# A fused attention and two-MoE kernel: order of weight loads, gate parts and w2 splits changed around the first routed tile

## What was changed

- SyncE loads the first two w_top pieces after the remaining w_soft pieces; before, they went ahead of them.
- TensorE runs the second gate part ahead of the rank product, and the third ahead of reading the tile bounds; it runs nine filling matmuls more in three places of the soft MoE's second group.
- ScalarE stores the coefficient rows after its one-hot copy; it splits the first half of expert 0 ahead of `g_out(0)`, and splits the second half of expert 0 and the first half of expert 1 ahead of the first tile.
- The other one-hot product goes from VectorE to GpSimd; GpSimd gives up its half of the high split and takes over the low split of the first half.
- The first two gathers run one after the other on one semaphore, and wait for both index lists.

The diff, without the lines that only rename or add semaphores:

```diff
@@ -545,25 +545,20 @@
             sp.wait_ge(soft_sum, 2)
             load_ahead(sp, 3)
 
-            def load_w1t(e, x):
-                at_ = (e // 4) * WH + x * DC * BANK
-                sp.dma_start(wslots[e % 4][:, at_:at_ + DC * BANK], w_top[e][:, x * DC * BANK:(x + 1) * DC * BANK]) \
-                    .then_inc(w1t_in[e][x], 16)
-
-            sp.wait_ge(h1_ps, 1)
-            for e in range(2):
-                load_w1t(e, 0)
             for q in range(1, 4):
                 sp.wait_ge(h1_ps if q < 2 else y1_ps, q % 2 + 1)
                 for s in range(4):
                     load(sp, s, w_soft[4 + s], q)
 
-            for e in range(2, 4):
-                load_w1t(e, 0)
-            for half, x in ((0, 1), (1, 0), (1, 1)):
-                sp.wait_ge(y1_ps if half else h1_ps, 3 + x)
-                for e in range(4 * half, 4 * half + 4):
-                    load_w1t(e, x)
+            for half in range(2):
+                for x in range(2):
+                    if (half, x) != (0, 0):
+                        sp.wait_ge(y1_ps if half else h1_ps, 3 + x)
+                    for s in range(4):
+                        at_ = half * WH + x * DC * BANK
+                        sp.dma_start(wslots[s][:, at_:at_ + DC * BANK],
+                                     w_top[4 * half + s][:, x * DC * BANK:(x + 1) * DC * BANK]) \
+                            .then_inc(w1t_in[4 * half + s][x], 16)
             sp.wait_ge(g_ps, 2)
             for e in range(4):
                 load_w2t(sp, e)
@@ -845,7 +840,7 @@
                             pe.wait_ge(ahead_in[s], 16)
                         else:
                             pe.wait_ge(w_in[s][x], 16 * g + 16)
-                            if g == 1 and s in (1, 2):
+                            if g == 1 and s < 3:
                                 unread(7, 9)
                     for c in range(DC):
                         for s in range(4):
@@ -918,19 +913,19 @@
                     last.then_inc(g_rep, 1)
 
             g_part(0, 0)
+            g_part(0, 1)
 
             pe.wait_ge(st, 4)
             r_hot = rt[8].rearrange("p t e -> p (t e)")
             nc.tensor.matmul(bank(B_Y, TT * E), tri, r_hot, start=True, stop=True)
             nc.tensor.matmul(bank(B_Y, TT * E, TT * E), ones, r_hot, start=True, stop=True).then_inc(sp_, 1)
 
-            g_part(0, 1)
+            g_part(1, 0)
             pe.wait_ge(rt_ready, 1)
             bounds = tile_bounds(pe)
-            g_part(1, 0)
 
             pe.wait_ge(hot_act, 1)
-            pe.wait_ge(hot_hi, 1)
+            pe.wait_ge(hot_pool, 1)
             for a in range(PICKS):
                 if a % 12 == 0:
                     pe.wait_ge(hot_dve, a // 12 + 1)
@@ -952,6 +947,7 @@
             f_trans(0)
             for e in range(4, 6):
                 g_stack(e)
+            pe.wait_ge(w_lo_first, 1)
             for e in range(E):
                 t0, t1 = bounds[e], bounds[e + 1]
                 pe.wait_ge(g_ev[0], e + 1)
@@ -968,7 +964,8 @@
 
                     for f in range(FC):
                         if f % 4 == 0:
-                            pe.wait_ge(w_lo, 2 * e + f // 4 + 1)
+                            if 2 * e + f // 4 > 0:
+                                pe.wait_ge(w_lo, 2 * e + f // 4)
                             pe.wait_ge(f_hc, 2 * i + f // 4 + 1)
                         for part_, w in enumerate((w2_hi[e % 4], w2_lo[e % 4])):
                             nc.tensor.matmul(bank(B_Y), h_hi[:, f, :], w[:, f, :],
@@ -1165,27 +1162,27 @@
             nc.scalar.activation(small[4], small[3], ACT.Exp).then_inc(sa, 1)
             nc.scalar.copy(pick, more[:, M_PICK:MW].rearrange("p (q w) -> p q w", q=4)).then_inc(pick_set, 1)
             g_high(0, 0)
+            g_high(0, 1)
+            act.wait_ge(hot_set, 1)
+            nc.scalar.activation(hi_hot[:, :, 1, :], col_hot, ACT.Copy, scale=cst[:, C_BACK:C_BACK + 1]).then_inc(hot_act, 1)
             act.wait_ge(rows_set, 1)
             act.dma_start(xs_dram[0:ROWS, :].rearrange("(p a) r -> p (a r)", a=PICKS),
                           rows_f).then_inc(tabled, 16)
-            g_high(0, 1)
-            act.wait_ge(hot_set, 1)
-            nc.scalar.activation(hi_hot[:, :, 1, :], col_hot, ACT.Copy, scale=cst[:, C_BACK:C_BACK + 1]).then_inc(hot_act, 1)
             act.wait_ge(rt_ready, 1)
             bounds = tile_bounds(act)
             act.wait_ge(tabled, 16)
             g_high(1, 0)
             g_high(1, 1)
+            w2_high(0, 0)
             g_out(0)
             g_out(1)
-            w2_high(0, 0)
 
             def c_high(need):
                 act.wait_ge(f_t, need)
                 nc.scalar.copy(cs, bank(B_X, P)).then_inc(f_cs, 1)
 
             def x_copy(n, slot):
-                act.wait_ge(*((x_first, 16) if isinstance(n, int) and n == 0 else (x_ready, 16 * n)))
+                act.wait_ge(x_ready, 16 * n + 16)
                 nc.scalar.copy(x_cur.rearrange("p (r s) -> p r s", r=4),
                                slot.unsqueeze(1).broadcast_to([P, 4, SL])).then_inc(x_c, 1)
 
@@ -1193,7 +1190,9 @@
             g_out(2)
             g_out(3)
             c_high(1)
+            w2_high(0, 1)
             x_copy(1, x_ring[:, SL:2 * SL])
+            w2_high(1, 0)
             for e in range(E):
                 t0, t1 = bounds[e], bounds[e + 1]
                 if 0 < e <= 4:
@@ -1207,15 +1206,13 @@
                             .then_inc(f_hc, 1)
                     c_high(i + 2)
                     x_copy(i + 2, x_ring[:, bass.ds((i + 2) % 2 * SL, SL)])
-                if e == 0:
-                    w2_high(1, 0)
                 if e < E - 1:
                     w2_high(e + 1, 1)
                 if e < E - 2:
                     w2_high(e + 2, 0)
                 if e < 4:
                     g_out(e + 4, 2)
-            hold(act, x_ready, 16 * bounds[E] + 32)
+            hold(act, x_ready, 16 * bounds[E] + 48)
             hold(act, x_c, bounds[E] + 2)
             act.sem_inc(x_c, 1)
 
@@ -1466,10 +1463,6 @@
 
             nc.vector.tensor_tensor(col_hot, iota_b[:, 0:COLS].unsqueeze(1).broadcast_to([P, PICKS, COLS]),
                                     spread(tile_b, 0, PICKS, COLS), ALU.is_equal).then_inc(hot_set, 1)
-            dve.wait_ge(hot_set, 1)
-            nc.vector.tensor_tensor(hi_hot[:, :, 0, :], col_hot,
-                                    cst[:, C_PICK:C_PICK + PICKS].unsqueeze(2).broadcast_to([P, PICKS, COLS]),
-                                    ALU.mult).then_inc(hot_hi, 1)
             for n in range(3):
                 nc.vector.tensor_tensor(onehot[:, 12 * n:12 * n + 12, :],
                                         iota_b.unsqueeze(1).broadcast_to([P, 12, P]),
@@ -1486,7 +1479,7 @@
 
             def w2_low(e, n):
                 f = n * FC // 2
-                dve.wait_ge(*((w_hi, 1) if (e, n) == (0, 0) else (w_hi_pool, 1) if e == 0 else (w_hi, 2 * e + n)))
+                dve.wait_ge(w_hi, 2 * e + n + 1)
                 nc.vector.tensor_tensor(w2_lo[e % 4][:, f:f + FC // 2, :], w2t_of(e % 4)[:, f:f + FC // 2, :],
                                         w2_hi[e % 4][:, f:f + FC // 2, :].bitcast(F32), ALU.subtract) \
                     .then_inc(w_lo, 1)
@@ -1521,7 +1514,6 @@
                 nc.vector.tensor_copy(y_ring[:, bass.ds((i + 1) % 2 * D, D)], bank(B_Y)).then_inc(f_yc, 1)
 
             c_low(1)
-            w2_low(0, 0)
             w2_low(0, 1)
             for e in range(E):
                 t0, t1 = bounds[e], bounds[e + 1]
@@ -1646,35 +1638,37 @@
                 last = nc.gpsimd.tensor_tensor(rows_sb[k], cw,
                                                small[5 + k].unsqueeze(2).broadcast_to([P, TT, SL]), ALU.mult)
             last.then_inc(rows_set, 1)
+            pool.wait_ge(hot_set, 1)
+            nc.gpsimd.tensor_tensor(hi_hot[:, :, 0, :], col_hot,
+                                    cst[:, C_PICK:C_PICK + PICKS].unsqueeze(2).broadcast_to([P, PICKS, COLS]),
+                                    ALU.mult).then_inc(hot_pool, 1)
 
             def fetch(to, n, v, ready, count):
                 nc.gpsimd.tensor_copy(to, list_i[:, bass.ds(n, 1), v]).then_inc(ready, 1)
                 hold(pool, ready, count + 1)
 
-            def gather(slot, landed=x_ready):
+            def gather(slot):
                 nc.gpsimd.indirect_dma_start(
                     x_ring[:, slot * SL:slot * SL + SL], None, xs_dram[:, :], bass.IndirectOffsetOnAxis(ap=nowx[slot], axis=0),
-                    bounds_check=ROWS + P - 1, oob_is_err=True).then_inc(landed, 16)
+                    bounds_check=ROWS + P - 1, oob_is_err=True).then_inc(x_ready, 16)
 
             pool.sem_inc(out_free, 3)
             pool.wait_ge(rt_ready, 1)
             pairs = pool.value_load(tab[0:1, E + 1:E + 2], min_val=1, max_val=TILES // 2)
-            pool.wait_ge(idx_ready, 1)
+            pool.wait_ge(idx_ready, 2)
             pool.wait_ge(tabled, 16)
```

(30 more changed lines are left out.)

## The program it belongs to

```python
# q, k, v: (4, 8, 576, 64); scores keep the 32 largest of each row
attn = softmax(where(scores >= kth_largest(scores, 32), scores, -1e9)); x = attn @ v   # -> (2304, 512)
# soft MoE: 8 experts, 4 slots each, D=512, F=1024
logits = x @ phi
slot_in = softmax(logits, axis=0).T @ x
slot_out[e] = relu(slot_in[e] @ w1[e]) @ w2[e]
x = softmax(logits, axis=1) @ slot_out
# top-2 MoE: 8 experts
noisy = x @ w_gate + log1p(exp(x @ w_noise)) * noise
top2_w = softmax(the two largest of noisy)
out[rows of e] += top2_w * (relu(x[rows of e] @ w1[e]) @ w2[e])
```

## Baseline

| what | value |
| --- | --- |
| time, median of 3 | 1054.06 us (1053.89 to 1054.36) |
| the profiled execution | 1054.36 us, span 1052.6 us |
| TensorE busy, granted clock | 942.2 us (90%), 0.982 |
| VectorE, ScalarE, GpSimd busy | 781.2, 621.6, 612.3 us |
| DMA 680 to 740 us | share 1.01 to 1.02, 421 to 426 GB/s |
| DMA 760 to 780 us | share 0.25, 30 GB/s |
| TensorE 800 to 900 us | 97.84 us of 100 busy |

### Profiler output for the unedited kernel

One profiled execution on the slowest core, in us unless ns is written; L12 is line 12 of the kernel. 1 busy time (PEld: TensorE's weight loads), 2 busy tenths in 40 slices (PEclk: granted clock), 3 DMA queues, 4 the chain that ended last, 5 costly groups with the idle time before them and its releaser, 6 DMA issues.

```text
span 1052.6 us, 20912 instructions
## 1 busy us (share of the span) xinstructions
PE 942.2 (90%) x6211; PEld 666.0 (63%) x6211; DVE 781.2 (74%) x1517; ACT 621.6 (59%) x1268; POOL 612.3 (58%) x935
## 2 busy tenths in 40 slices
PE   3899999999998999999999989986899999999994
PEld 1566666666666666666666666332577788777783
DVE  5999999999999999999999993108543444345341
ACT  2788888788888888878888873102342333233220
POOL 3577777777777777777777770101354454454453
PEclk9999999999999999999999998998999999999998
DMA  9911210210210110110110015999734543423332
GB/s 347 421 61 35 70 30 19 70 47 2 70 48 14 57 48 14 58 48 14 57 48 14 2 42 211 414 421 425 294 52 102 122 111 44 121 34 42 42 42 32
DMA packets 25011, 109.07 MB, mean 104 GB/s; under 512 B 3360, under 2 KB 4832, under 8 KB 17760
## 3 DMA queue, kind: packets, MB, share of 16 engines
q1 hardware_dynamic: 17040, 87.82, 21.9%
q0 software_dynamic: 7168, 11.21, 8.4%
q10 hardware_dynamic: 720, 8.98, 2.2%
HBM read 88.39 MB, written 16.07 MB: 99 GB/s over the span
## 4 chain that ended last, share of the span: by engine, by line
DVE 28%; issue 24%; DMA 21%; PE 13%; POOL 8%; ACT 2%; POOLq 1%; DVEq 1%; SPq 1%; ACTq 0%
DMA out<-arena 14%; DVE arena L1247 8%; DVE arena L1243 5%; DVE arena L1235 5%; DVE arena L1231 4%; POOL arena L1563 3%; DVE arena L1239 3%; DMA arena<-w_top 3%; DMA arena<-w_soft 2%; DVE arena L1251 2%; PE psum L974 2%; PE psum L589 2%; POOL arena L1596 2%; DMA arena<-xs_rows,arena 1%; PE psum L614 1%
## 5 line engine op out<-in xcount | busy, mean ns | idle before, releaser
L1563 POOL TENSOR_SCALAR arena<-arena 128x576 bf16<-128x576 f32 x144 | 249.5, 1733 | 135.3 <-DVE arena L1231 128.9
L632 PE MATMUL psum<-arena 128*128 128x130 f32 x1550 | 215.1, 280 | 0.0
L632 PEld LDWEIGHTS psum<-arena 128*128 128x128 f32 x1550 | 180.3, 179 | 33.8 <-issue 4.8
L589 PE MATMUL psum<-arena 64*128 64x288 f32 (+1 forms) x640 | 111.8, 461 | 57.8 <-DVE arena L1239 52.1
L1521 DVE COPY arena<-psum 128x512 f32 x41 | 28.3, 691 | 154.2 <-PE psum L979 153.6
L974 PE MATMUL psum<-w_hi,h_hi 128*128 128x512 f32 x320 | 131.8, 412 | 11.3 <-DVE arena L1521 5.5
L1002 ACT ACTIVATE arena<-arena 128x576 bf16<-128x576 bf16 x144 | 98.6, 685 | 51.4 <-POOL arena L1563 50.9
L974 PE MATMUL psum<-w_lo,h_hi 128*128 128x512 f32 x320 | 127.7, 399 | 0.0
L1205 ACT ACTIVATE h_hi<-psum 128x512 fp32r<-128x512 f32 x80 | 43.5, 595 | 130.9 <-PE psum L962 130.8
L1235 DVE MAX8 arena<-psum 128x8 f32<-128x576 f32 x144 | 109.2, 758 | 12.0 <-PE psum L601 11.6
L996 ACT COPY arena<-psum 128x576 f32<-128x576 f32 x144 | 90.8, 630 | 38.2 <-PE psum L589 38.0
(11 more groups left out here) (240 smaller groups left out, 1605.4 us busy)
## 6 DMA issues: line engine op xcount, KB each, us to landing
weights<-w_soft SPq DMA_DIRECT2D x21, 1024.0 KB, 17.4
arena<-qkv SPq DMA_DIRECT2D x15, 864.0 KB, 4.4
weights<-w_top SPq DMA_DIRECT2D x12, 1024.0 KB, 25.9
arena<-w_soft SPq DMA_DIRECT2D x11, 1024.0 KB, 7.9
weights<-w_top SPq DMA_DIRECT2D x3, 2048.0 KB, 22.9
weights<-w_top ACTq DMA_DIRECT2D x3, 2048.0 KB, 8.0
arena<-qkv SPq DMA_DIRECT2D x16, 325.0 KB, 3.0
out<-arena SPq DMA_DIRECT2D x1, 4864.0 KB, 18.3
```

The costliest lines, as they stand in the source:

```text
L589: last = nc.tensor.matmul(bank(2 * (t % 2) + x, SH)[q0:q0 + rows, :], qT[u][half, w * P + q0:w * P + q0 + rows], kT[u][half, h * SH:(h + 1 ...
L632: last = nc.tensor.matmul(o_place(n, k)[0:rows, :], wT[0:kr, t % 2, kc, q0:q0 + rows], v_, start=(kc == 0), stop=(kc == KC - 1))
L1563: nc.gpsimd.tensor_scalar(hit[t % 2], s_sb[t % S_SLOTS], m8[t % S_SLOTS][:, 7:8], None, ALU.is_ge) \
```

## Forecast, written ahead of the run

The prediction took weight transfers to bound the kernel up to the first routed tile. It summed 1054.1 + 5.4 (later first w2 matmul) - 2.0 (change of expert) = 1057.5 us, between 1053.0 and 1062.0.

## Timing with the edit

Slower: a run takes 0.68% more time than it did.

The changed kernel took 1060.79 us (median of 4, 1059.08 to 1062.72) against 1053.97 us: ratio 1.0068, 95% interval 1.0041 to 1.0095, so 6.8 us slower. Run again on another chip it took 1061.07 us against 1052.09 us (ratio 1.0089, 1.0057 to 1.0121). The profiled execution has a span of 1059.6 us; the mean granted clock is 0.982 in both.

The account below looks back on a forecast made before the run.

Parts of the forecast that it names:

- the queue holds a backlog all the time, so the last w_top piece does not move: Weight queue up to the first routed tile: always backlogged, so the reordering leaves the last w_top landing (737.2) unchanged.
- the rank product behind the second gate part, near 721.4: TensorE: rank product, before at 717.4, waits for gate weights near 717; four half-clock matmul groups end it near 721.4.
- the gathers start near 743.5, held by the store of the row table: Routing: ScalarE issues the store behind its one-hot copy near 733, 9.5 us to land; gathers start 743.5, not 737.6.
- the second gather costs some 5 us, so the first w2 matmul is near 757.5: Before the first tile: second gather waits some 5 us for the first; first w2 matmul near 757.5, +5.4 us.
- the tiles run back to back, so the lag of the first reaches the end: Routed tiles on TensorE: they run back to back, so the first tile's +5.4 us reaches the end.
- 2.0 us given back at the second expert: Change to the second expert: one of ScalarE's three halves (5.51 us in a row) is already split, so -2.0 us.

## Review

### Why the prediction was right, and by too little

The forecast was slower, by 3.4 us, to 1057.5 us; the kernel became 6.8 us slower. Direction and place were right, and the sum was half of what came.

**The main cause.** The second gather now waits for the first to land, and it is reached by a list that comes later. Before, the gathers were issued 2.3 us apart (737.60 and 739.94) and were off the chain: the first tile waited for the last weight piece, landed at 737.2. In the changed kernel they were issued at 742.05 and 749.38 and took 6.47 and 6.88 us, and the tile waited for the second. With the two gathers in flight together and all else changed but the wait for the second list, the first w2 matmul started at 754.92 instead of 758.93, and the kernel was 0.23% slower than before instead of 0.68% (on another chip 0.89%). All first tiles can be read as two chains of which the later counts. The table has one trace for each kernel and two for the changed one; the landing is that for which TensorE's last gate part waited:

| kernel | last w_top piece lands | first gather issued | first w2 matmul |
| --- | --- | --- | --- |
| before | 737.2 | 737.60 | 752.07 |
| new load order alone | 739.3 | 739.91 | 754.19 |
| all but gathers and splits | 740.1 | 741.57 | 754.96 |
| all, two gathers in flight | 740.0 | 741.53 | 754.92 |
| gathers and splits alone | 736.9 | 738.77 | 755.03 |
| all, early loads back | 737.5 | 740.09 | 756.40 |
| all | 739.4 | 742.05 | 758.93 |
| all, second trace | 740.9 | 743.63 | 760.32 |

In the first four rows the gathers are in flight together, and the tile follows the landing by 14.8 to 14.9 us; in the last four they run one after the other, and it follows the first gather by 16.3 to 16.9 us. Each half of the change alone costs 2.9 to 3.0 us at the first tile: the lists, the gate order and the loads by the landing, the gathers by their own chain. With both, the late list is paid as well: 1.2 us for waiting for both lists (738.77 against 737.60), 1.3 us for gate order and one-hot (740.09), 2.0 us for the load order (742.05). The last is 3.5 us against the second trace (743.63), which was 1.6 us late already when the w_soft pieces were issued.

**Step: the queue holds a backlog all the time, so the last w_top piece does not move.** This failed. The queue ran empty from 660 to 665 us (share 0.03 against 1.01), because the next w_soft pieces were not issued before 664.7 us, when TensorE had read their places. In the kernel before the backlog of this stretch was the two w_top pieces themselves, and the change took them away. The last piece came 2.1 us later, with the new load order alone too (739.3). In the changed kernel this went through the second gate part and the list: putting the two pieces back had the first gather 2.0 us earlier. The length of the gap varies: in a second trace of the changed kernel the share was 0.97 from 660 to 665 and 0.54 from 665 to 670. Steadier is the time from the issue of the next w_soft pieces to the landing of the last w_top piece: 71.9 to 72.2 us in the three traces with the two pieces ahead, 74.6 to 75.0 us in the five without.

**Step: the rank product behind the second gate part, near 721.4.** It held in the sum: 721.72 us, by luck in the parts. The weights came at 718.0 and not near 717, and the four groups ran at full clock, 3.6 us, not at half. The one-hot of columns, expected near 731, was done at 729.9.

**Step: the gathers start near 743.5, held by the store of the row table.** Start 742.05; the reason was wrong. ScalarE issued the store at 729.96, beside its one-hot copy and not behind it, and it took 8.4 us to land, so it was there near 738.4. What held the gathers was the list, at 740.9, behind which GpSimd waited 6.34 us. On the way to it VectorE had stood still for 2.9 us beside GpSimd's one-hot product; the last section shows this.

**Step: the second gather costs some 5 us, so the first w2 matmul is near 757.5.** Right in kind, 1.4 us short, and the term that was mis-sized is the gather: each took 6.5 to 6.9 us while the weight loads still ran, where 5 was expected and no row stood behind it. The trace of the kernel before had it (6.4 us for its first two); over all 44 gathers of either kernel the median from issue to landing is 2.6 us. GpSimd's subtraction, forecast at 4.3 us to near 755.5, took 4.54 us to 754.99, but it was not the last; ScalarE's split behind the second gather was.

**Step: the tiles run back to back, so the lag of the first reaches the end.** Partly. The first tile had its 16 w2 matmuls at half clock for longer, 6.50 us against 5.54 (5.92 in the second trace). The wait alone does not settle the clock here: 3.2 us ahead of that tile gave 5.54 us in the kernel before and 4.00 us in the one with gathers and splits put back, and in two traces of the changed kernel the seventh tile, behind the same gather wait of ScalarE (7.20 and 7.16 us), took 5.55 and 4.0 us for its 16.

The Trainium skill, TensorE: Matmul & The Clock Gate, Part 1, says that the number of matmuls at the lower clock differs from run to run of the same kernel; it counts them at the kernel's start. The two traces of the changed kernel agree for a wait in its middle, with 5.55 against 4.0 us for the same 16 matmuls.

**Step: 2.0 us given back at the second expert.** The 2.1 us came there (VectorE's copies of the tiles' results lagged the kernel before by 7.82 us ahead of it and by 5.71 behind) and were gone two tiles later (7.95 us). The change of expert had hidden a gather that runs beside a 2 MB weight load: it is issued at 796.52 and there near 804.2, ScalarE waits 7.20 us for it, and the tile after runs at half clock. In the second trace of the changed kernel, where that tile ran at full clock, 1.5 us of the lag stayed given back (8.63 to 7.16 us). So the term was worth 0 to 1.5 us and not 2.0. About 1.4 us at the first matmul, 1.0 us of slower matmuls in the first tile and 2 us here make up 4.4 of the 4.7 us by which the lag at the end of the first trace (8.1 us) exceeds the forecast 3.4 us. How the rest of the jitter, some 1 us each way, comes about stays open.

### What to carry to other kernels

Where two chains meet at one point, write down the landing or the issue at the head of each and its length: a change that only lengthens the earlier one is free up to the gap, and a second change can use the gap up. Here a list 4.0 us late cost the first tile nothing while the two gathers were in flight together (741.57 against 737.60), and was paid for in full once they ran one after the other. A gather that waits for the one before it pays the whole time to landing, and beside bulk loads that was more than twice its median over the kernel (6.5 to 6.9 against 2.6 us). Before moving loads, look at the share of the queue in every stretch the move touches; pieces that look early may be what fills it.

### What the runs showed of the hardware

Beside an elementwise operation of GpSimd, VectorE's operation with two inputs in SBUF stood all but still. In the changed kernel VectorE builds the three one-hot pieces while GpSimd multiplies its own. The view by source line of the three pieces, durations as min/median/max, before and after:

```profile
L1474 DVE TENSOR_TENSOR arena<-arena x3: 1748/1750/1750, 729.0 to 732.4; 128x1536 bf16<-128x1536 bf16 x3
```

```profile
L1467 DVE TENSOR_TENSOR arena<-arena x3: 1746/1753/4648, 729.8 to 736.1; 128x1536 bf16<-128x1536 bf16 x3
```

The GpSimd operation beside them, from the timeline:

```profile
730.00 4.54 POOL L1642 TENSOR_TENSOR arena<-arena 128x1728 bf16<-128x1728 bf16 x1 [6.76 <-DVE arena L1464]
```

One piece took 4,648 ns instead of 1,750. It began at 731.50 and ended at 736.1, 1.6 us after GpSimd's operation (734.5); the piece ahead of it, which had begun before GpSimd did, and the one behind it were not slowed. So the 1.96 us that VectorE saved by giving the product away cost it 2.9 us.

The same with the low split. In the changed kernel VectorE's subtraction at 751.81 took 5.33 us instead of 2.29 and ended at 757.14, 2.15 us after GpSimd's (754.99). With gathers and splits alone changed the two overlap for less time, and VectorE loses less:

```profile
747.02 4.55 POOL L1672 TENSOR_TENSOR w_lo<-weights,w_hi 128x2048 fp32r<-128x2048 f32 x1
748.73 5.00 DVE L1493 TENSOR_TENSOR w_lo<-weights,w_hi 128x2048 fp32r<-128x2048 f32 x1 [1.19 <-ACT w_hi L1165]
```

With the two gathers in flight and all else changed, VectorE comes behind GpSimd and loses nothing:

```profile
746.93 4.63 POOL L1666 TENSOR_TENSOR w_lo<-weights,w_hi 128x2048 fp32r<-128x2048 f32 x1 [2.02 <-ACT w_hi L1160]
751.77 2.29 DVE L1484 TENSOR_TENSOR w_lo<-weights,w_hi 128x2048 fp32r<-128x2048 f32 x1 [1.19 <-ACT w_hi L1160]
```

From VectorE's start to GpSimd's end it is 3.04 us in the one-hot, 3.18 us in the low split and 2.84 us in the low split with gathers and splits alone changed; VectorE took 2.90, 3.04 and 2.71 us longer. So it made next to no headway while GpSimd's operation lasted, and was not merely slowed.

The Trainium skill, SBUF — State Buffer, "SBUF: two separate sides", says that the two engines' shared ports are a lock held for a whole instruction: the second to start, if VectorE has two inputs in SBUF and GpSimd reads there, is blocked in full and not slowed in part. The traces agree: 2.7 to 3.0 us of waiting, and then about the usual duration.
